# Streamed matmul tiles moved to 192 bytes past a multiple of 256 in an attention and two-mixture kernel

## The edit

Two of four constants change: the place of the streamed (moving) tiles modulo 256 bytes, for the first mixture from 32 to 192 and for the second from 64 to 192. The weights' place is 0 before and after.

```diff
         LINE = 256
-        MOVING1, WEIGHTS1, MOVING, WEIGHTS = 32, 0, 64, 0
+        MOVING1, WEIGHTS1, MOVING, WEIGHTS = 192, 0, 192, 0
         behind = lambda at, by: (at - by + LINE - 1) // LINE * LINE + by
```

## The computation

```python
batch, n_heads, seq, head_dim = (4, 8, 768, 48)     # attention
n_tokens, d_model, d_ff = (3072, 384, 1024)         # both mixtures; 8 experts
for t in range(S):
    cur = np.einsum('bhd,bhe->bhde', u[None] * kt, vt)
    y[:, :, t] = np.einsum('bhd,bhde->bhe', rt, state + cur)
    state = wt[:, :, :, None] * state + np.einsum('bhd,bhe->bhde', kt, vt)
...
a = x @ w1
b = x @ w2
h = a * b @ w3
x = h @ w_out
...
P = np.exp(logits)                                  # logits = x @ w_gate, less its maximum
for _ in range(8):
    P /= P.sum(1, keepdims=True) + 1e-09
    P /= P.sum(0, keepdims=True) + 1e-09
    P *= N / E
for e in range(E):
    h = np.maximum(x @ w1[e], 0.0)
    ye = h @ w2[e]
    out += P[:, e:e + 1] * ye
```

## Baseline

| what | value |
|---|---|
| time, median of 3 (lowest, highest) | 2032.05 us (2030.87, 2035.93) |
| profiled execution, its own time | 2033.01 us |
| profiled execution, span of the trace | 2031.2 us |
| TensorE matmul, busy | 1992.4 us, 98% |
| TensorE weight load, busy | 1666.3 us, 82% |
| VectorE, busy | 1359.3 us, 67% |
| ScalarE, busy | 792.2 us, 39% |
| GpSimd, busy | 599.4 us, 30% |
| chain that ended last | PE 90%, DVE 5%, issue 2%, ACT 1%, DMA 1% |

### Profiler output for the unedited kernel

The page is one execution under the profiler, slowest core; times in us unless marked ns, Lnnn a source line. Parts: engine busy times, 40 slices in busy tenths (PEclk is TensorE's granted clock), DMA queues, the critical chain, the costliest instruction groups (busy, mean ns, idle before and its releaser), DMA issues.

```text
span 2031.2 us, 40259 instructions
## 1 busy us (share of the span) xinstructions
PE 1992.4 (98%) x16048; PEld 1666.3 (82%) x16048; DVE 1359.3 (67%) x2123; ACT 792.2 (39%) x1454; POOL 599.4 (30%) x873
## 2 busy tenths in 40 slices
PE   7899999999999999999999999999999999999999
PEld 4699999999877778777878888888877888888887
DVE  4677777773686777787696556665677655566656
ACT  4545555553434333333343333333334333333332
POOL 2466776770574677670030000000020000000000
PEclk9999999999999999999999999999999999999999
DMA  9543443330266677775534444344444344444442
GB/s 222 106 124 100 117 124 109 111 98 27 101 242 233 230 254 259 249 253 184 175 126 145 163 150 164 125 168 138 160 143 135 133 158 165 146 156 136 162 138 94
DMA packets 118521, 316.11 MB, mean 156 GB/s; under 512 B 11856, under 2 KB 45552, under 8 KB 118336
## 3 DMA queue, kind: packets, MB, share of 16 engines
q1 hardware_dynamic: 102432, 259.07, 39.4%
q0 software_dynamic: 14944, 53.68, 7.6%
q10 hardware_dynamic: 960, 0.79, 0.2%
HBM read 239.87 MB, written 71.27 MB: 153 GB/s over the span
## 4 chain that ended last, share of the span: by engine, by line
PE 90%; DVE 5%; issue 2%; ACT 1%; DMA 1%; SPq 0%; POOL 0%; DVEq 0%; ACTq 0%
PE ps L1604 23%; PE ps L1605 23%; PE ps L1606 22%; PE ps L1408 5%; PE ps L1409 4%; PE ps L1410 4%; PE ps L1481 2%; PE ps L1431 2%; PE ps L1520 1%; PE ps L1522 1%; DVE xs_lo L1106 1%; DVE tb L1331 1%; DVE h_lo L1299 1%; DVE tb L1294 1%; PE ps L1503 1%
## 5 line engine op out<-in xcount | busy, mean ns | idle before, releaser
L1021 ACT ACTIVATE h_hi<-tb 128x512 fp32r<-128x512 f32 x378 | 238.9, 632 | 609.3 <-DVE tb L1331 571.9
L1604 PE MATMUL ps<-h_hi,w 128*128 128x512 f32 x1152 | 452.7, 393 | 0.9 <-DVE h_lo L1299 0.8
L1605 PE MATMUL ps<-h_lo,w 128*128 128x512 f32 x1152 | 452.6, 393 | 0.0
L1606 PE MATMUL ps<-h_hi,w 128*128 128x512 f32 x1152 | 449.2, 390 | 0.0
L821 ACT ACTIVATE tb<-ps 128x512 f32<-128x512 f32 x378 | 225.1, 596 | 342.6 <-PE ps L1606 334.3
L1299 DVE SCALAR_TENSOR_TENSOR h_lo<-tb,h_hi 128x512 fp32r<-128x512 f32 x382 | 274.5, 745 | 84.0 <-ACT h_hi L1021 81.0
L1294 DVE TENSOR_TENSOR tb<-ps,tb 128x512 f32<-128x512 f32 x252 | 173.1, 687 | 177.6 <-PE ps L1606 177.1
L1290 DVE TENSOR_TENSOR tb<-tb,ps 128x512 f32<-128x512 f32 x252 | 172.2, 685 | 173.4 <-PE ps L1606 173.2
L1331 DVE SCALAR_TENSOR_TENSOR tb<-tb,Pb 128x512 f32<-128x512 f32 x348 | 258.7, 743 | 25.0 <-DVE tb L1294 0.9
L1604 PEld LDWEIGHTS ps<-h_hi,w 128*128 128x128 f32 x1152 | 216.3, 188 | 52.9 <-issue 4.1
L1606 PEld LDWEIGHTS ps<-h_hi,w 128*128 128x128 f32 x1152 | 216.3, 188 | 47.9
(11 more groups left out here) (158 smaller groups left out, 3274.7 us busy)
## 6 DMA issues: line engine op xcount, KB each, us to landing
early<-w_rows SPq DMA_DIRECT2D x63, 1024.0 KB, 5.4
late<-w_rows SPq DMA_DIRECT2D x63, 896.0 KB, 5.1
w<-w_rows SPq DMA_DIRECT2D x128, 384.0 KB, 4.3
w_rows<-batch POOLq DMA_DIRECT2D x105, 384.0 KB, 3.5
w_rows<-w SPq DMA_DIRECT2D x64, 384.0 KB, 3.1
Pb<-p_rows SPq DMA_DIRECT2D x24, 512.0 KB, 6.0
w_raw<-w POOLq DMA_DIRECT2D x16, 576.0 KB, 5.9
w_raw<-w SPq DMA_DIRECT2D x16, 576.0 KB, 6.1
```

Of the source, the lines that this page charges most:

```text
L1021: nc.scalar.activation(h_hi[:, slot_of(G, b), :], tb[:, t_of(G, b), :], ACT.Relu).then_inc(h_hi_made, 1)
L1604: mm(o, w_hi, x_hi, start=start, stop=False, skip_group_check=True)
L1605: mm(o, w_hi, x_lo, start=False, stop=False, skip_group_check=True)
L1606: return mm(o, w_lo, x_hi, start=False, stop=stop, skip_group_check=True)
```

## Forecast, written ahead of the run

The prediction took TensorE's back-to-back matmuls to bound the kernel. With no instruction changed and line counts and loads equal, it added no net term and forecast 2033 us, between 2012 and 2058.

## Measured

Change in run time: +1.1%.

| what | before | after |
|---|---|---|
| time, median of the runs taken side by side | 2033.1 us | 2055.43 us (2052.58 to 2057.37) |
| ratio, 95% interval | | 1.0108 (1.0096 to 1.0121) |
| profiled execution, its own time | 2033.01 us | 2052.58 us |
| profiled execution, span of the trace | 2031.2 us | 2050.8 us |
| TensorE matmul, busy | 1992.4 us | 2013.9 us |

The changed kernel is 22.3 us, 1.1%, slower. It runs the same instructions in the same order on each engine. Of the engines' busy times only that of TensorE's matmuls moved by more than 3 us: it grew by 21.5 us.

What follows compares the result with a forecast made beforehand.

Steps and rivals of the forecast that it cites:

- the likeliest case: Whole kernel: time within 0.3% of before, chance 0.41, against faster 0.26 and slower 0.33.
- What bounds the kernel: TensorE, busy 98 to nearly 100% in the later stretches; only matmul start intervals or little idle time move the end.
- The forecast of almost no change: Whole kernel: line counts and loads being equal, the time was put at 2033 us.
- equal counts of 256-byte lines touched: Streamed rows: 512 columns touch nine lines from 64 and 192; 256 columns touch five from 32 and 192.
- the excess over one column a cycle: Matmul intervals: 16 ns over 213 at 512 columns, 10 ns over 107 at 256; placement might move it, sign open.
- The rival of the prediction: Both mixtures: two reads meet more often, 24 us more in all, 2056 us; slower had chance 0.33.
- The ceiling of 127 us: All matmuls: 6,345 x 0.016 + 2,592 x 0.010 = 127 us, estimated as the most placement could give back.
- the shift of the tiles of VectorE and ScalarE: Second tiles of these two engines shift too, claimed to be off the path; no size given.

## Afterwards

### Why the prediction held the time in its range and missed the likeliest case

The main cause of the measured outcome is this. In the second mixture each matmul of 512 columns starts 4.2 ns later after the one ahead of it (229.1 to 233.3 ns), because the place of the streamed tile was changed against that of the weights: from 64 to 192 bytes past them, modulo 256. With the weights moved to 128 as well, which restores the distance of 64 while the streamed tiles stay at 192, the kernel took 2032.35 us against 2031.81 us. With the streamed tiles left at 64 and the weights alone moved to 128, which makes the distance 192, it took 2057.5 us. So the two places together decide. That it is their distance, and not whether both tiles start in the same 128-byte half of a 256-byte line, is not shown, as both rules fit these runs.

- What bounds the kernel: TensorE's rate of matmuls. This was right for the second mixture, which took 20.2 us longer while the traced execution grew by 19.6 us. It was not right for the first part. There the 256-column matmuls went some 2.8 ns faster when their streamed tiles alone were moved, about 7 us in all. The kernel took 2030.66 us against 2032.34 us, a gain that can't be told from zero, as TensorE's idle time in that part grew by 3.2 us and its start into the second mixture came only 2.1 us earlier.
- The forecast of almost no change, 2033 us as the likeliest time, rested on equal counts of 256-byte lines touched (nine and nine, five and five) and equal loads. This is the step that failed. The counts are equal, and the time still rose by 22.3 us, so the number of lines touched does not set the cost between 64 and 192.
- The thought that the excess over one column a cycle comes from how TensorE's two reads meet, and that their distance could move it, was named but given no sign. The runs show that the places of the two tiles count together. They do not show inside TensorE or the memory how the two reads meet: what makes that the likeliest reading is that neither tile's own place matters alone, and that a weight load of 188 ns runs in each interval of 229 ns.
- The rival of the prediction, 3 ns more on each long matmul and 2 ns on each short one, gave 24 us and 2056 us; the measured time is 2055.43 us. That the sum fits is luck, as its terms miss in both directions. The long matmuls lost 4.2 ns instead of 3, 27 us instead of 19, of which 7 us came back from gaps in which TensorE had waited. The short ones, for which the sum has 5 us more, went faster (117.2 to 115.3 ns in the changed kernel), and next to nothing of that reached the end.
- The ceiling of 127 us for what placement could give back was an estimate from one column a cycle. The best placement run, distance 0 in the second mixture, gave 13.9 us of it.
- That the shift of the tiles of VectorE and ScalarE is off the path fits the runs. With `tb`, `Pb` and all streamed tiles left where they were modulo 256 and only the weights moved, the full loss was there (2057.5 us); with the first mixture's streamed tiles moved and the attention tiles behind them, there was none (2030.66 us).

### What to carry to other kernels

Where TensorE runs back to back with a weight load for every matmul, lay out the streamed tile and the weights as a pair: their places modulo 256 were worth 34.5 us of some 2,050 here, between distance 0 (2018.49 us) and 192 (2052.95 us) in the second mixture, with not one instruction changed. Test placement by moving both tiles together and then the other tile alone; a test that moves only one of them can't tell its place from its distance. Test each shape by itself: 192 bytes was the slow place for 512 columns, and faster than 32 for 256 columns. Look for such a loss in the number of matmuls in a fixed stretch, since the busy share stays near 100% whatever the interval is.

### What the runs showed of the hardware that was not expected

Where the two operands lie in SBUF against one another changes the matmul rate: 227.1, 229.1 and 233.2 ns for 512 columns at distances 0, 64 and 192, at the full granted clock. The weight load itself stayed at 188 ns in each trace, so the loss shows in the starts of the matmuls and not in the length of the loads. The Trainium skill, "TensorE: Matmul & The Clock Gate", section "Step-by-step: what each phase is for", says that TensorE reads SBUF through two independent ports, one for the streamed operand and one for the weights. The runs with moved weights (2032.35 us with the streamed tiles moved along, 2057.5 us without) differ from that: where one operand lies changes what the place of the other costs, so here the two reads do not look free of one another.

The same page of the Trainium skill, "TensorE: Matmul & The Clock Gate", section "Wait — 56ns, not 53.3ns?", measures a warm interval of 215.7 ns at 512 columns. The best placement here still lies 11.4 ns above that figure (227.1 less 215.7); what the rest is, no run here shows.

Matmuls of 256 columns reacted the other way: with the streamed tiles of the first mixture moved from 32 to 192 past the weights, the mean interval fell from 117.2 to 114.4 ns. Neither a cost that rises with the distance nor one that starts with different halves of a line explains that. Whether 32 is a costly place, or the shorter row makes the difference, is open.
